# The last network's two input layers computed with Strassen's seven products

## What was changed

Layers a and b are computed by Strassen's scheme, one level, in Winograd's form. There are two blocks of 768 tokens (each as two halves of 384), and each pair of 128-column hidden blocks is one unit of work ("pair"; 12 in all). Instead of eight products of quarter matrices there are seven, each of two 128-deep steps and 384 columns. GpSimd forms four sums of the weight quarters for every pair and layer, in place of a loaded chunk; DVE and GpSimd form four sums of the quarters of x for every block, and seven operands are split. DVE combines the seven products of each layer as they come out of the one PSUM bank that the layer has. The products of layers a and b alternate, and groups of three w_out matmuls stand after the first twelve of the fourteen. The output uses six banks, and the ring has nine slots. Blank lines are left out below.

```diff
--- before.py
+++ after.py
...
-        NRING = 10
+        NRING = 9
...
+            def sums(i, s):
+                c = NCE + 5 * i + 2 * s
+                n = 4 * (2 * i + s)
+                pool.wait_ge(w_in[c % NRAW], 16 * (c // NRAW + 1))
+                wait_split(pool, c + 1 - NRAW)
+                w = RAW[c % NRAW].rearrange("p (k f) -> p k f", k=KC)
+                a11, a12, a21, a22 = (w[:, 2 * j:2 * j + 2, f * P:(f + 1) * P] for f in range(2) for j in range(2))
+                s1, s2, s3, s4 = (RAW[(c + 1) % NRAW][:, m * 256:(m + 1) * 256].rearrange("p (k f) -> p k f", k=2) for m in range(4))
+                pool.tensor_tensor(s1, a21, a22, ALU.add).then_inc(mixed, 1)
+                pool.tensor_tensor(s3, a11, a21, ALU.subtract).then_inc(mixed, 1)
+                pool.wait_ge(mixed, n + 1)
+                pool.tensor_tensor(s2, s1, a11, ALU.subtract).then_inc(mixed, 1)
+                pool.wait_ge(mixed, n + 3)
+                pool.tensor_tensor(s4, a12, s2, ALU.subtract).then_inc(mixed, 1)
+                pool.wait_ge(mixed, n + 4)
+                pool.engine_nop().then_inc(w_in[(c + 1) % NRAW], 16)
...
+            def x_differences(sb):
+                b11, b12, b21, b22 = x_parts(sb)
+                t3, t4 = x_mix(sb, 3), x_mix(sb, 6)
+                pool.tensor_tensor(t3, b22, b12, ALU.subtract).then_inc(x_sum_p, 1)
+                if sb:
+                    sums(NPR * sb + 1, 0)
+                pool.wait_ge(x_sum_p, 3 * sb + 1)
+                pool.tensor_tensor(t4, t3, b11, ALU.add).then_inc(x_sum_p, 1)
+                pool.wait_ge(x_sum_p, 3 * sb + 2)
+                pool.tensor_tensor(t4, t4, b21, ALU.subtract).then_inc(x_sum_p, 1)
...
+            for i in range(2):
+                for s in range(2):
+                    sums(i, s)
+            pool.wait_ge(dve_clear, 1)
+            x_differences(0)
+            for i in range(2, NPR + 1):
+                for s in range(2):
+                    sums(i, s)
+            x_differences(1)
+            sums(NPR + 1, 1)
+            scatter(0)
+            for i in range(NPR + 2, PAIRS):
+                for s in range(2):
+                    sums(i, s)
+            scatter(1)
...
+            def pair(i):
+                def chunk(n):
+                    for c in next_chunk(i, n):
+                        chunk_high(c)
+                def operands(at, *ns):
+                    if i == at:
+                        for n in ns:
+                            x_high(0 if at == 0 else 1, n)
+                def product_high(q):
+                    p = i - 1 if q == 3 else i
+                    if p < 0:
+                        return
+                    act.wait_ge(g_done, 4 * p + q + 1)
+                    need(act, o_ps, 4 * p + q - 3)
+                    act.activation(GS[q][0], CQ[q], ACT.Copy).then_inc(g_hi, 1)
+                if i < PAIRS:
+                    for s, (ps, done) in enumerate(((a_ps, a_act), (b_ps, b_act))):
+                        act.wait_ge(ps, 7 * i + 1)
+                        act.activation(U2[s], PTP[:, s, 0:TH], ACT.Copy).then_inc(done, 1)
+                    operands(0, 2)
+                    operands(0, 3, 4)
+                product_high(3)
+                if i == PAIRS:
+                    return
+                chunk(1)
+                product_high(0)
+                operands(0, 5, 6)
+                operands(NPR - 1, 0, 1)
+                operands(NPR, 6)
+                chunk(2)
+                product_high(1)
+                chunk(3)
+                operands(NPR - 1, 2)
+                product_high(2)
+                chunk(4)
+                chunk(5)
+                operands(NPR - 1, 3, 4, 5)
+            for i in range(PAIRS + 1):
+                pair(i)
...
+            def x_sums(sb):
+                b11, b12, b21, b22 = x_parts(sb)
+                t1, t2 = x_mix(sb, 4), x_mix(sb, 2)
+                tt(t1, b12, b11, ALU.subtract).then_inc(x_sum, 1)
+                dve.wait_ge(x_sum, 2 * sb + 1)
+                tt(t2, b22, t1, ALU.subtract).then_inc(x_sum, 1)
+            def x_low(sb, n, high=x_hi, low=x_lo):
+                if n in (0, 1, 5):
+                    src = x_parts(sb)[{0: 0, 1: 2, 5: 3}[n]]
+                else:
+                    src = x_mix(sb, n)
+                dve.wait_ge(high, 7 * sb + n + 1)
+                tt(XO[n][1], src, XO[n][0].bitcast(f32), ALU.subtract).then_inc(low, 1)
...
+            def pair(i):
+                A, B_ = PTP[:, 0, 0:TH], PTP[:, 1, 0:TH]
+                def chunk(n):
+                    for c in next_chunk(i, n):
+                        chunk_low(c)
+                def operands(at, *ns):
+                    if i == at:
+                        for n in ns:
+                            x_low(0 if at == 0 else 1, n)
+                def product_low(q):
+                    p = i - 1 if q == 3 else i
+                    if p < 0:
+                        return
+                    dve.wait_ge(g_hi, 4 * p + q + 1)
+                    tt(GS[q][1], CQ[q], GS[q][0].bitcast(f32), ALU.subtract).then_inc(g_lo, 1)
+                if i == PAIRS:
+                    return product_low(3)
+                operands(0, 2)
+                dve.wait_ge(a_act, i + 1)
+                dve.wait_ge(a_ps, 7 * i + 2)
+                tt(CQ[0], A, U2[0], ALU.add).then_inc(a_dve, 1)
+                dve.wait_ge(b_act, i + 1)
+                dve.wait_ge(b_ps, 7 * i + 2)
+                tt(c22, B_, U2[1], ALU.add).then_inc(b_dve, 1)
+                dve.wait_ge(a_dve, 7 * i + 1)
+                dve.wait_ge(b_dve, 7 * i + 1)
+                tt(CQ[0], c22, CQ[0], ALU.mult).then_inc(g_done, 1)
+                product_low(3)
+                operands(0, 3)
+                dve.wait_ge(a_ps, 7 * i + 3)
+                tt(U2[0], A, U2[0], ALU.add).then_inc(a_dve, 1)
+                dve.wait_ge(b_ps, 7 * i + 3)
+                tt(U2[1], B_, U2[1], ALU.add).then_inc(b_dve, 1)
+                operands(0, 4)
+                chunk(1)
+                if i == NPR:
+                    scale_out(0, 0, 1)
+                product_low(0)
+                operands(NPR - 1, 0, 1)
+                operands(NPR, 6)
+                dve.wait_ge(a_ps, 7 * i + 4)
+                dve.wait_ge(a_dve, 7 * i + 2)
+                tt(U3[0], A, U2[0], ALU.add).then_inc(a_dve, 1)
+                dve.wait_ge(b_ps, 7 * i + 4)
+                dve.wait_ge(b_dve, 7 * i + 2)
+                tt(U3[1], B_, U2[1], ALU.add).then_inc(b_dve, 1)
+                if i == NPR:
+                    scale_out(0, 2, 3)
+                operands(0, 5)
+                chunk(2)
+                dve.wait_ge(a_ps, 7 * i + 5)
+                dve.wait_ge(a_dve, 7 * i + 3)
+                tt(CQ[1], A, U3[0], ALU.add).then_inc(a_dve, 1)
+                tt(U2[0], A, U2[0], ALU.add).then_inc(a_dve, 1)
+                if i == NPR:
+                    scale_out(0, 4)
+                dve.wait_ge(b_ps, 7 * i + 5)
+                dve.wait_ge(b_dve, 7 * i + 3)
+                tt(c22, B_, U3[1], ALU.add).then_inc(b_dve, 1)
+                tt(U2[1], B_, U2[1], ALU.add).then_inc(b_dve, 1)
+                if i == NPR:
+                    scale_out(0, 5)
+                dve.wait_ge(a_dve, 7 * i + 5)
+                dve.wait_ge(b_dve, 7 * i + 5)
+                tt(CQ[1], c22, CQ[1], ALU.mult).then_inc(g_done, 1)
+                operands(0, 6)
+                if i == NPR - 1:
+                    x_sums(1)
+                if i == 0:
+                    dve.wait_ge(x_sum_p, 2)
+                dve.wait_ge(a_ps, 7 * i + 6)
+                tt(CQ[2], A, U2[0], ALU.add).then_inc(a_dve, 1)
+                dve.wait_ge(b_ps, 7 * i + 6)
+                tt(U2[1], B_, U2[1], ALU.add).then_inc(b_dve, 1)
+                dve.wait_ge(a_dve, 7 * i + 6)
+                dve.wait_ge(b_dve, 7 * i + 6)
+                tt(CQ[2], U2[1], CQ[2], ALU.mult).then_inc(g_done, 1)
+                product_low(1)
+                chunk(3)
+                operands(NPR - 1, 2)
+                dve.wait_ge(a_ps, 7 * i + 7)
+                tt(CQ[3], U3[0], A, ALU.subtract).then_inc(a_dve, 1)
+                dve.wait_ge(b_ps, 7 * i + 7)
+                tt(U3[1], U3[1], B_, ALU.subtract).then_inc(b_dve, 1)
+                dve.wait_ge(a_dve, 7 * i + 7)
+                dve.wait_ge(b_dve, 7 * i + 7)
+                tt(CQ[3], U3[1], CQ[3], ALU.mult).then_inc(g_done, 1)
+                product_low(2)
+                chunk(4)
+                chunk(5)
+                operands(NPR - 1, 3, 4, 5)
+            for i in range(PAIRS + 1):
+                pair(i)
+            scale_out(1, *range(6))
...
+            def unit(i, n, s):
+                c = NCE + 5 * i + 2 * s
+                wait_split(pe, c + (n not in (0, 1, 6)))
+                if n == 1:
+                    pe.wait_ge((a_act, b_act)[s], i + 1)
+                else:
```

(200 more changed lines are left out.)

1 line of the change is left out of this document (removed).

## The computation

```python
def _moe2_ref(x, w_a, w_b, w_out):        # x 1536x512, w_a and w_b 512x1536, w_out 1536x512, float32
    a = x @ w_a
    b = x @ w_b
    return (a * b @ w_out).astype(np.float32)

def reference(**kwargs):
    attn_out = _attn_ref(**attn_kwargs)   # 2 batches, 8 heads, 768 positions, 64 values
    x = attn_out.transpose(0, 2, 1, 3).reshape(B * S, H * D)
    x = _moe_ref(x=x, **moe_kwargs)       # each token through one of 8 experts, 512 -> 1024 -> 512
    return _moe2_ref(x=x, **moe2_kwargs)
```

## Where the time went without the edit

| what | value |
|---|---|
| time, median of 3 runs (lowest to highest) | 781.03 us (780.4 to 782.75) |
| the profiled execution: time, span | 779.76 us, 778.1 us |
| busy share of the span: PE, DVE, ACT, POOL | 96%, 68%, 57%, 22% |
| first matmul of the last network | 474.56 us |
| 500 to 585 us, busy: PE, DVE, ACT, POOL | 85.00, 37.29, 30.26, 2.95 us |
| 765 us to the end, busy: PE, DVE | 5.04, 4.21 us |
| DVE, scaling one output tile, 128x512 | 804 ns |
| granted TensorE clock, whole span | 0.985 |

### One profiled run, no edit

How to read it: one execution, slowest core, us unless ns; L and a number is a source line. 1 busy time by engine, 2 the same in 40 slices (tenths; PEclk the granted TensorE clock), 3 DMA queues, 4 the chain that set the end, 5 groups by cost and what they waited for, 6 DMA issues and landing times.

```text
span 778.1 us, 13696 instructions
## 1 busy us (share of the span) xinstructions
PE 749.8 (96%) x4312; PEld 670.6 (86%) x4312; DVE 530.9 (68%) x1091; ACT 443.0 (57%) x884; POOL 170.3 (22%) x223
## 2 busy tenths in 40 slices
PE   7999999999999898999999998999999999999995
PEld 5899999999999887899999996888888888888884
DVE  6999989999999887888888885433454334643322
ACT  4787888778788664677777774324343233432310
POOL 8384434544546316100000000000010000010001
PEclk9999999999999996999999999999999999999999
DMA  4252222323221405756666664322333323342001
GB/s 127 73 187 80 70 74 76 81 68 88 71 76 43 137 11 167 249 193 210 215 206 210 213 209 146 97 96 82 115 115 125 106 82 106 115 132 81 1 1 54
DMA packets 66198, 89.27 MB, mean 115 GB/s; under 512 B 6816, under 2 KB 48736, under 8 KB 66144
## 3 DMA queue, kind: packets, MB, share of 16 engines
q1 hardware_dynamic: 62688, 79.15, 33.4%
q0 software_dynamic: 3456, 9.44, 3.6%
HBM read 74.52 MB, written 6.29 MB: 104 GB/s over the span
## 4 chain that ended last, share of the span: by engine, by line
PE 90%; DVE 6%; issue 1%; DMA 1%; ACT 1%; POOL 0%; POOLq 0%; ACTq 0%; DVEq 0%
PE PTP L1561 25%; PE SP L1561 12%; PE OT L1416 8%; PE SP L1384 8%; PE PTP L1573 7%; PE SP L1580 7%; PE PTP L1435 6%; PE PTP L1574 3%; PE SP L1581 3%; PE PRB L1338 3%; PE OT L1401 3%; PE PRB L1313 2%; DVE FR L919 2%; DVE AR L1025 1%; DVE FR L992 1%
## 5 line engine op out<-in xcount | busy, mean ns | idle before, releaser
L932 DVE TENSOR_TENSOR FR<-AR,FR 128x1024 fp32r<-128x1024 f32 (+3 forms) x191 | 180.9, 959 | 154.3 <-ACT FR L753 124.2
L1561 PE MATMUL PTP<-FR 128*128 128x512 f32 x864 | 203.1, 391 | 3.0 <-DVE FR L932 3.0
L1561 PEld LDWEIGHTS PTP<-FR 128*128 128x128 f32 x864 | 163.2, 189 | 37.3 <-issue 3.3
L753 ACT ACTIVATE FR<-AR 128x1024 fp32r<-128x1024 f32 x114 | 118.4, 1053 | 0.2 <-DMA AR<-in_moe_w_a_dram 0.2
L648 POOL DMA_INDIRECT out_dram<-AR x12 | 11.7, 975 | 447.0 <-DVE AR L1280 445.2
L1561 PE MATMUL SP<-FR 128*128 128x512 f32 x432 | 103.6, 389 | 0.0
L684 ACT ACTIVATE FR<-PTP 128x384 fp32r<-128x384 f32 x188 | 82.7, 496 | 31.7 <-PE PTP L1435 31.4
L670 ACT ACTIVATE AR<-SP,AR 128x768 f32<-128x768 f32 x95 | 95.0, 1000 | 7.2 <-DVE AR L982 5.4
L992 DVE TENSOR_TENSOR FR<-PTP,FR 128x384 fp32r<-128x384 f32 x186 | 94.6, 550 | 2.9 <-ACT FR L684 2.3
L1561 PEld LDWEIGHTS SP<-FR 128*128 128x128 f32 x432 | 81.1, 188 | 16.8
L1025 DVE TENSOR_REDUCE AR<-SP 128x1 f32<-128x768 f32 x96 | 91.3, 951 | 5.5 <-PE SP L1384 3.9
(11 more groups left out here) (150 smaller groups left out, 951.2 us busy)
## 6 DMA issues: line engine op xcount, KB each, us to landing
AR<-in_moe_w_dram SPq DMA_DIRECT2D x64, 512.0 KB, 4.3
AR<-in_moe_w_a_dram SPq DMA_DIRECT2D x18, 512.0 KB, 3.4
AR<-in_moe_w_b_dram SPq DMA_DIRECT2D x18, 512.0 KB, 3.4
AR<-in_moe_w_out_dram SPq DMA_DIRECT2D x18, 512.0 KB, 4.3
FR<-FR SPq DMA_DIRECT2D x32, 192.0 KB, 2.7
AR<-in_q_dram SPq DMA_DIRECT2D x16, 192.0 KB, 2.5
AR<-in_k_dram SPq DMA_DIRECT2D x16, 192.0 KB, 2.4
AR<-in_v_dram SPq DMA_DIRECT2D x16, 192.0 KB, 2.4
```

Source lines behind the costliest of these rows:

```text
L753: act.activation(ring(c)[0], RAW[c % NRAW], ACT.Copy).then_inc(chunk_hi, 1)
L932: return dve.tensor_tensor(out, a, b, op)
L1561: ins = pe.matmul(ps, l, r, start=first and m == 0, stop=last and m == 2)
```

## On the chip

The edit cost 1.8% of the run time.

The kernel took 795.62 us (median of 4 runs, 794.28 to 797.01) and the kernel before, in runs beside it, 781.21 us: a ratio of 1.0182, with a 95% interval of 1.0155 to 1.0209. It is slower by 14.4 us. The profiled executions have spans of 792.8 and 778.1 us, 14.7 us apart.

The account below looks back on a forecast made before the run. PE was taken as never resting before; afterwards DVE's late reading of each layer's one bank would stall it. Terms -21.5 + 14 + 5 + 5 + 1.5 = +4 us gave 785 us, range 771 to 797 for 8 in 10.

Parts of the forecast that it names:

- The sum: Forecast net change of the kernel's time: -21.5 + 14 + 5 + 5 + 1.5 = +4 us.
- The saving: Last network's PE: 864 matmuls of 512 columns become 1008 of 384, 195.9 us becomes 174.4, 21.5 us less.
- the two places where x is prepared: First pair and change between blocks: DVE's sums and splits of x hold up PE, about 5 us lost at each.
- the end: After the last products: DVE scales six tiles slower than PE finishes them, 1 to 2 us.
- the gap between pairs: End of each pair: PE waits about 1.25 us for DVE to read a's seventh product; eleven times, 14 us.
- GpSimd's sums had time to spare: Last network: eight GpSimd sums of 256 columns per pair, about 0.7 us each, have time to spare.
- an estimate of 0.95 us for each DVE operation on x: First pair: two sums of x and five operand splits on DVE, about 0.95 us each from the splits' rate.
- DVE's six scalings: End of the kernel: DVE's scaling of six output tiles, slower than PE finishes them, costs 1 to 2 us.
- The other side: DVE reaches banks in time, stall 0.3 us, changeovers cost half: about 769 us; chance 0.37 for faster by over 0.3%.

## Looking back

### Why the prediction was right, and where its terms were off

The forecast was slower, 785 us in a range of 771 to 797; measured were 795.6 us. The idea behind it was right: Strassen's scheme saves TensorE work but turns it into work of VectorE, whose fixed order and single PSUM bank per layer then hold TensorE up. The sum was 10 us too low, and the measured time lies near the top of the range. That it lies in the range is partly luck, for errors of both signs cancelled in part. The saving was put 6.1 us too high; the two places where x is prepared were put 8.3 us too low, the end 0.4, and the later start of 1.3 us was left out. Against that, the gap between pairs was put 4 us too high, and the 1.7 us that the kernel before lost over its own work were not counted.

**The main cause.** The change cut TensorE's own work in the last network by 15.4 us but added 28.4 us in which it waited or ran at the lower clock. Two separate mechanisms make up most of the loss, and each was removed alone. First, at the end of each pair DVE split a weight chunk (1.22 us) before it read the seventh products, so that their bank came free late. With the split moved behind the reading and nothing else changed, the kernel took 785.2 us, 4.7 over the kernel before instead of 14.4. Second, GpSimd's new sums and DVE's operations with two SBUF operands shut each other out. With GpSimd's sums cut to one column the kernel took 783.2 us, 2.7 over the kernel before. With both edits it took 774.4 us, less than the 780.5 us of the kernel before in the same comparison: 20.6 us of loss gone, more than the whole 14.4.

**The saving on TensorE was put at 21.5 us and was 15.4.** Before, 36 slots (128 hidden columns of one block each) of 8.16 us made 293.8 us. After, a pair without waits takes 23.2 us, so 12 of them 278.4. The forecast had counted 22.7 us per pair, from 0.173 us for a matmul of 384 columns in a run of four in the attention and 0.227 for one of 512 columns in a run of twelve. Here products of six matmuls alternate with groups of three, and nine matmuls take 1.76 us instead of 1.72. Twelve such groups in a pair, 0.04 us each, are the half microsecond by which a pair is longer. Why the short alternating groups run slower was not tried.

**The gap between pairs was put at 1.25 us, 14 us in all, and was 0.9 us, 10 us in all.** The mechanism was right and was shown by the moved split: the distance from pair to pair fell from 24.1 to 23.2 us. The size was off by a quarter. Part of that is the chain before the reading: the forecast had 2.9 us from the sum after b's sixth product to the reading of a's seventh, and it took 2.74, because an operation of DVE starts up to 0.1 us before the one in front of it ends where it does not need its result (0.47 us after the start of one of 0.56). For the same reason its work in an ordinary pair was 17.1 us and not 18.2. The rest of the difference was not traced.

**The two places where x is prepared were put at 5 us each and cost 8 and 10.** The first pair has 16.8 us of TensorE work (23.2 less nine output groups of 0.71 us: the last pair, which has nine more than an ordinary one, took 29.67) and took 26.1; without the usual gap of 0.9 that is 8.4 us lost. The two pairs around the change of blocks took 58.1 us for 46.4 of work; without their two gaps that is 9.9 us. The failed step was the statement that GpSimd's sums had time to spare and cost nothing, together with an estimate of 0.95 us for each DVE operation on x. Alone these operations do take 0.95 us, as the run without GpSimd's sums showed. Beside GpSimd the sums took 2.12 us and the splits 1.18. The attention of the kernel before could not show this: DVE's splits of 384 columns there had an operand in PSUM (0.55 us, with GpSimd busy 46% of the time from 100 to 200 us), and that kind was not slowed in the changed kernel either. The one-column sums gave back 2.0 us in the first pair and 6.5 us at the change of blocks. With the moved split as well, the first pair took 22.2 us, 5.4 over its work, and the change of blocks 50.3 us, 3.9 over its work: near the 5 and 5 us of the forecast, which had counted DVE's work as if GpSimd did nothing beside it.

**TensorE's clock added to both places.** The granted clock was 0.87 over the first pair and 0.94 over the pair before the change of blocks, that is, part of each ran at 1.2 GHz instead of 2.4, in the second case right after TensorE had stood for 3.3 us (0.51 from 624 to 626 us). At (1 - 0.87) x 26.1 and (1 - 0.94) x 29.2 that is at most 3.4 us of the first loss and 1.8 us of the second. In the run without GpSimd's sums the clock at the change of blocks was 1.00, and in the first pair still 0.86, so that these sums are not what lowered it there. The kernel before also had a slow stretch at the start of this network (0.94 over its first 26 us), after 3.0 us without matmuls. How the waits and the clock share the loss was not separated by a run.

**What the forecast left out.** GpSimd's first weight sums ran beside the end of the experts. The last network began 1.3 us later than before and 2.6 us later than in the run with one-column sums. At the end there are six scatters on GpSimd, 1.28 us apart, where there were four: the time from the last matmul to the end grew from 8.1 to 10.0 us. The forecast had blamed DVE's six scalings there, with 1.5 us: near in size, but the scatters are what follows last. This was read from the traces and not tried.

The terms as measured, on the two profiled executions: TensorE's work -15.4; the waits with the lower clock +28.4 (8 ordinary gaps 7.4, first pair 9.3, change of blocks 11.7), less the 1.7 us that TensorE lost over its pure work before (770.04 - 474.56 - 293.8); a later start +1.3; a longer end +1.9. The sum is +14.5 us, the spans differ by 14.7.

**The other side** named in the forecast was 769 us, if DVE reached the banks in time and the changes of operands cost half. The two edits together came to 774 us, so that way was real, with the stall between pairs gone altogether, the changes of operands at 5.4 and 3.9 us and the smaller saving; the kernel as written did not take it.

### What to carry to other kernels

When work moves from TensorE to the element-wise engines, compare not the averages but the order: between two products into one PSUM bank, add up everything that stands before the reading in the reader's program, and put splits and copies that nobody waits for behind the read. Here one 1.2 us operation, moved by two places, was worth 9.7 us. "GpSimd has time to spare" says nothing of what its work does to VectorE: look which VectorE operations beside it take both operands from SBUF, and count those as running after GpSimd's, as they did here, not beside them.

### What the runs showed that was not expected

DVE and GpSimd did not share SBUF bandwidth but took turns: a DVE sum of 768 columns took 0.96 us alone and about 2.5 us beside a GpSimd sum of 2.0 to 2.4 us, and ended 0.8 us after GpSimd's. DVE's operations with one operand in PSUM were untouched (0.55 us for 384 columns in both cases). In ordinary pairs GpSimd's weight sums cost TensorE nothing that shows: a pair took 24.1 us with and without them, and 23.2 with the moved split, again with and without. The whole cost of about 11 us fell on three short places, the end of the experts, the first pair and the change of blocks, where DVE had several operations in a row with both operands in SBUF.
